# Bonus products of six units in 64x64 tiles, and a new place for a carry and two lows

## The chip, the cores and the metric

The kernel runs on one core of one Trainium2 chip. The metric is the device time of one execution in microseconds; less is better. The numbers here are medians of several executions, and one further execution was recorded by the hardware profiler.

## What is computed

The reference runs three blocks one after the other, on batch 2, 8 heads, 768 steps and head size 48 (384 channels). The first is a recurrence with decays w and a bonus u for the current step; the second and third are MLPs.

```python
for t in range(S):
    cur = np.einsum('bhd,bhe->bhde', u[None] * kt, vt)
    y[:, :, t] = np.einsum('bhd,bhde->bhe', rt, state + cur)
    state = wt[:, :, :, None] * state + np.einsum('bhd,bhe->bhde', kt, vt)
...
xk = mu_k * x + (1.0 - mu_k) * x_prev
xr = mu_r * x + (1.0 - mu_r) * x_prev
k = np.maximum(xk @ w_k, 0.0)
x = sigmoid(xr @ w_r) * (k * k @ w_v)
...
h = gelu(x @ w_in); u, v = halves of h
out = x + (u * (w_sg @ norm(v) * g_ln + b_sg)) @ w_out
```

## The kernel before

**Units and stages.** The 768 steps are cut into 6 chunks of 128. A unit is one chunk of one batch, so there are 12 units (0 to 11). Channels lie on the partitions: two heads in the two halves of 64 rows, four pairs of heads side by side. Stage s of the first MLP works on the chunk of units 2s and 2s + 1, while the attention of units 2s + 2 (called a) and 2s + 3 (called b) goes on between its tiles. The second MLP follows after all stages.

**One unit of attention.** VectorE makes the running decays: `scan_on` (forward product, L1511, its end copied to `total`, L1529), `scan_back` (backward product L1537, and `k_in` = keys times decays, L1545) and `queries` (`r_in`, L1553). TensorE then does:

- `scores` (L787, for units 0 and 1 L769): products of k_in and r_in into `ps`; VectorE masks them into `att` (L1572, for units 0 and 1 L1563).
- `keys_by_step` (L798): a transpose of k_in into `pkt`, copied by ScalarE to `k_tok` (L1195).
- `bonus` (L826): GpSimd multiplies r and k to `rkp` (`products`, L656), TensorE sums it with u over the channels of a head, and VectorE multiplies the result with v (L1584) in place in `inw`.
- `add_state` (L856): keys times values are added in the PSUM bank `pu`. For units 0 and 1 `carry` (L1609) on VectorE reads `pu` and makes the new state; later units have `add_on` (L1593) to z first and then a carry. `added_read` lets TensorE write `pu` again only when it has been read; for unit 2 that is `state_done` at 2, the count of carry(0) and carry(1).
- `from_state` (L877) and `from_half` (L901), for units 0 and 1 `from_chunk` (L917): the outputs y from the state and from the masked scores. VectorE adds the bonus (L1625, L1641). `move_last` (L927) shifts the last pair of heads of units 0 and 1.

In `outputs(un, following)` TensorE does this in the order bonus, add_state, from_state, half of from_half, scores of the following unit, the rest of from_half.

**One stage of the MLP.** Every fp32 product is split in a high and a low part, so there are three matmuls for one. Tiles of 128x512 PSUM columns go round the three banks of `dense`: gates ("r"), four key tiles (K0 to K3) and two value tiles ("v", V0 and V1), all in L950 but the first gates (L997). For key tile n ScalarE makes relu (L1277), the high part of its square k_h (L1281) and the full square sq (L1287); the low part k_l = sq - k_h is made by VectorE for tiles 0 and 1 of stage 0 (L1703) and by GpSimd otherwise (L681). There are two buffers for relu and sq, so square j waits for low j - 2. V0 reads k_l of tile n at its steps 2n and 2n + 1. The lows of the weights wv, which V0 of stage 0 reads last, are VectorE's (L432).

**What sets the order.** Each engine has one instruction stream in the order of the code: for TensorE, ScalarE and VectorE loops over the stages with a branch of their own for stages 0 and 1. Semaphores that only count up join them. SyncE issues nearly all transfers; ScalarE issues one of y of unit 3 and of unit 5 (`hand_on`). A flag that tells whether decays leave the range in which this form is exact is summed on TensorE (`flag_of`, L837) and read out by ScalarE (`flag_out`, L1224) once a stage.

## Time and profile before

| what | value |
|---|---|
| median of 3 runs | 313.51 us |
| lowest, highest | 313.47, 313.57 us |
| the profiled execution | 313.42 us |
| its span, first to last instruction | 311.7 us |
| TensorE busy | 305.7 us, 98% |
| VectorE, ScalarE, GpSimd busy | 199.6, 160.6, 110.7 us |

In the profile TensorE's matmuls are called PE, its weight loads PEld, VectorE DVE, ScalarE ACT, GpSimd POOL. A matmul's end is modelled and matmuls overlap in the pipeline, so TensorE is read by the distance from one start to the next. An fp32 matmul stands as two records. The other three engines also show starts up to 0.1 us before the end of the instruction ahead.

### The profile page before, as it was taken

What the parts mean: (1) busy time and instruction counts of PE and PEld (TensorE: products, weight loads), DVE (VectorE), ACT (ScalarE), POOL (GpSimd) and SP (SyncE); (2) the same over time, 40 slices, a digit from 0 to 9 for tenths busy, and PEclk for the clock granted to TensorE, in tenths of its full rate; (3) what the DMA queues carried; (4) which work ended last, traced back from release to release, by engine and by line L of the source; (5) the groups of instructions that cost most, each with busy time, mean ns of one, the idle gap of its engine ahead of it and who ended that gap; (6) DMA issues with size and microseconds to landing.
All of it is one profiled execution on the core that took longest, in us unless ns stands there. A gap on an engine that the chain in (4) does not pass through costs nothing.

```text
span 311.7 us, 7362 instructions
## 1 busy us (share of the span) xinstructions
PE 305.7 (98%) x2882; PEld 289.8 (93%) x2882; DVE 199.6 (64%) x348; ACT 160.6 (52%) x334; POOL 110.7 (36%) x107
## 2 busy tenths in 40 slices
PE   7999999999999999999999999999999999999996
PEld 2779899999999999999999998999999989999995
DVE  6889898977996989697151469936437265034332
ACT  6569877854676567457656937652113045311100
POOL 7540350038056416614600605741331058122310
PEclk9999999999999999999999999999999999999999
DMA  7999008117205503200051271000000300000012
GB/s 220 401 394 409 26 17 325 48 21 267 104 6 192 182 14 106 96 4 2 9 188 74 90 254 62 0 2 0 2 0 30 124 0 0 2 0 0 3 50 101
DMA packets 11177, 29.83 MB, mean 96 GB/s; under 512 B 1216, under 2 KB 5888, under 8 KB 9856
## 3 DMA queue, kind: packets, MB, share of 16 engines
q1 hardware_dynamic: 10720, 28.85, 25.3%
q8 instruction: 23, 0.38, 0.5%
q10 hardware_dynamic: 416, 0.45, 0.4%
q14 instruction: 18, 0.15, 0.1%
HBM read 26.45 MB, written 2.36 MB: 92 GB/s over the span
## 4 chain that ended last, share of the span: by engine, by line
PE 94%; DVE 3%; DMA 1%; issue 1%; ACT 0%; DVEq 0%; ACTq 0%
PE dense L950 39%; PE dense L384 5%; PE dense L383 5%; PE dense L382 5%; PE puy L384 3%; PE puy L383 3%; PE ps L383 3%; PE puy L382 3%; PE ps L382 3%; PE ps L384 3%; PE ps L787 2%; PE puy L901 2%; PE puy L877 2%; PE puy L856 2%; PE pkt L384 2%; PE pkt L383 2%
## 5 line engine op out<-in xcount | busy, mean ns | idle before, releaser
L681 POOL TENSOR_TENSOR k_l<-sq,k_h 128x512 fp32r<-128x512 f32 x22 | 29.2, 1330 | 34.2 <-ACT sq L1287 27.7
L950 PE MATMUL dense<-xkr_h,wk_h 128*128 128x256 f32 x144 | 38.5, 290 | 0.0
L950 PE MATMUL dense<-k_h,wv_h 128*128 128x256 f32 x144 | 38.4, 288 | 0.0
L950 PE MATMUL dense<-k_h,wv_l 128*128 128x256 f32 x144 | 36.6, 283 | 0.0
L950 PE MATMUL dense<-xkr_h,wk_l 128*128 128x256 f32 x144 | 36.3, 284 | 0.1
L950 PE MATMUL dense<-k_l,wv_h 128*128 128x256 f32 x144 | 33.0, 283 | 0.0
L748 POOL TENSOR_TENSOR gated_l<-gf,gated_h 128x384 fp32r<-128x384 f32 x16 | 16.2, 1012 | 46.4 <-ACT gated_h L1436 36.4
L950 PE MATMUL dense<-xkr_l,wk_h 128*128 128x256 f32 x144 | 30.4, 283 | 0.0
L1436 ACT CAST gated_h<-gf 128x384 fp32r<-128x384 f32 x16 | 8.2, 514 | 42.9 <-DVE gf L1863 42.9
L950 PEld LDWEIGHTS dense<-xkr_h,wk_h 128*128 128x128 f32 x144 | 27.6, 191 | 0.3
L950 PEld LDWEIGHTS dense<-k_h,wv_h 128*128 128x128 f32 x144 | 27.0, 192 | 0.4
L950 PEld LDWEIGHTS dense<-xkr_h,wk_l 128*128 128x128 f32 x144 | 26.8, 192 | 0.3 <-ACT wk_h L1173 0.3
L950 PEld LDWEIGHTS dense<-k_h,wv_l 128*128 128x128 f32 x144 | 26.6, 192 | 0.0
L950 PEld LDWEIGHTS dense<-k_l,wv_h 128*128 128x128 f32 x144 | 24.2, 192 | 0.0
L950 PEld LDWEIGHTS dense<-xkr_l,wk_h 128*128 128x128 f32 x144 | 23.3, 192 | 0.0
L656 POOL TENSOR_TENSOR rkp<-inw 128x512 f32<-128x512 f32 x6 | 7.7, 1288 | 40.2 <-DVE r_in L1553 23.4
L1650 DVE SCALAR_TENSOR_TENSOR xf<-X,omu,xf 128x256 f32<-128x256 f32 x36 | 17.6, 510 | 5.4 <-ACT xf L1241 5.3
L1241 ACT ACTIVATE xf<-X,par 128x256 f32<-128x256 f32 x36 | 17.5, 504 | 5.6 <-DMA X<-y 5.3
L722 POOL TENSOR_TENSOR rstd<-vare,half_neg 128x1 f32<-128x1 f32 x12 | 9.3, 773 | 29.8 <-DVE vare L1841 29.8
L1251 ACT CAST xkr_h<-xf 128x256 fp32r<-128x256 f32 x35 | 13.9, 399 | 8.3 <-DVE xf L1650 8.3
L1277 ACT ACTIVATE relu<-dense 128x512 f32<-128x512 f32 x24 | 14.2, 590 | 7.7 <-PE dense L950 7.7
L730 POOL TENSOR_TENSOR vn_l<-vf,vn_h 128x512 fp32r<-128x512 f32 x12 | 16.9, 1416 | 2.2 <-ACT vn_h L1397 2.2
(263 smaller groups left out, 901.2 us busy)
## 6 DMA issues: line engine op xcount, KB each, us to landing
inw<-in_units SPq DMA_DIRECT2D x10, 1026.5 KB, 5.0
vb<-in_vT SPq DMA_DIRECT2D x12, 384.0 KB, 7.1
wsg_raw<-in_wsgT SPq DMA_DIRECT2D x1, 2304.0 KB, 9.6
out_y<-y_out SPq DMA_DIRECT2D x12, 192.0 KB, 1.9
wk_raw<-in_moe_w_k SPq DMA_DIRECT2D x3, 512.0 KB, 11.2
wv_raw<-in_moe_w_v SPq DMA_DIRECT2D x4, 384.0 KB, 15.1
win_raw<-in_moe_w_in SPq DMA_DIRECT2D x3, 512.0 KB, 4.3
inw<-in_units SPq DMA_DIRECT2D x2, 512.0 KB, 5.3
```

Of the source, the lines that this page charges most:

```text
L382: pe.matmul(o, a_h, b_h, start=first and n == 0, stop=False, skip_group_check=True)
L383: pe.matmul(o, a_h, b_l, start=False, stop=False, skip_group_check=True)
L384: mm = pe.matmul(o, a_l, b_h, start=False, stop=last and n == len(pairs) - 1, skip_group_check=True)
L681: pool.tensor_tensor(k2_l[:, 2 * n:2 * n + 2], sq[:, j % 2].rearrange("p (g t) -> p g t", g=2), k2_h[:, 2 * n:2 * n + 2], ALU.subtract).th ...
L722: pool.tensor_tensor(rstd[:, t:t + 1], vare[:, t:t + 1], half_neg[:], ALU.pow).then_inc(rstd_done, 1)
L730: pool.tensor_tensor(vn_l[:, t], vf[:, n % 2], vn_h[:, t], ALU.subtract).then_inc(vnl_done, 1)
L748: pool.tensor_tensor(gated_l[:, x, cols], gf[:, ng % 2], gated_h[:, x, cols], ALU.subtract).then_inc(gl_done, 1)
L950: return pe.matmul(pm[bk][:, n * T:(n + 1) * T], weight[:, t, cols], inputs[:, t], start=first, stop=last, skip_group_check=True)
L1241: act.activation(batches(xf[:, kt, n]), X[:, s % 2, kt, :, 1:C + 1], ACT.Identity, scale=mu[:, n, kt:kt + 1]).then_inc(t_done, 1)
L1251: act.copy(xkr_h[:, n, kt], xf[:, kt, n]).then_inc(xh_done, 1)
L1277: act.activation(relu[:, j % 2], pm[bk][:], ACT.Relu).then_inc(m_free[bk], 1)
L1650: dve.scalar_tensor_tensor(out=batches(xf[:, kt, n]), in0=X[:, s % 2, kt, :, 0:C], scalar=omu[:, n, kt:kt + 1], in1=batches(xf[:, kt, n]), ...
```

## The change

- The bonus products of units 0 to 5 are eight matmuls of 64 rows by 64 columns instead of four of 128x128, one for each head. Their results stand in two banks, 256 columns in each: for unit 0 in the upper halves of `puy`, for unit 1 in `ps`, for units 2 and 3 in `dense` 0 and 1, for units 4 and 5 in `ps`. With the places go the waits: bonus(0) on TensorE waits for the first flag, bonus(2) for key tiles K1 and K2 to be emptied, bonus(3) for VectorE's bonus(2), bonus(4) and bonus(5) for the masks of their units, the scores of units 5 and 6 for VectorE's bonus before, V0 of stage 0 for bonus(3). The first flag place of stage 1 moves to another bank.
- Unit 1 gets its own `total` copy, and carry(1) multiplies by it in place of prod. Carry(1) is now behind bonus(2) on VectorE.
- The two key lows of VectorE in stage 0 both stand behind bonus(3); key lows 2 and 3 of GpSimd are behind its products of unit 4, which come earlier.
- On ScalarE the squares of tiles 2 and 3 stand behind both checks, K3's relu and the flag; the fills of `heads` (`all_heads`, eight 64x64 instructions) go from stage 0 to stage 1.
- GpSimd's `products` wait for their inputs or for the reciprocals instead of for the queries. In stage 1 VectorE does queries(5) behind the mask of unit 4. `move_last(0)` comes ahead of the last pair of unit 1 on TensorE.

**VectorE, stage 0, from the forward scan of unit 3 on.** The decays of unit 3, the mask of unit 2 (`att`), `k_l`, and the bonus of unit 2 (`inw<-pkt` or `inw<-dense`) stand here; `state<-puy` is carry(1). Before:

```order
L1609 TENSOR_TENSOR state<-puy,prod 128x256
L1511 SCALAR_TENSOR_TENSOR prod<-inw,one 128x516
L1525 RECIPROCAL ends<-prod 128x4
L1529 COPY total<-prod 128x4
L1572 COPY_PREDICATED att<-earlier,ps 128x768
L1703 TENSOR_TENSOR k_l<-sq,k_h 128x512
L1537 SCALAR_TENSOR_TENSOR suffix<-inw,ends 128x516
L1545 TENSOR_TENSOR k_in<-inw,suffix 128x512
L1553 TENSOR_TENSOR r_in<-inw,prod 128x512
L1584 TENSOR_TENSOR inw<-pkt,inw 128x512
L1625 TENSOR_TENSOR y_67<-puy,inw 128x128
```

Now:

```order
L1544 SCALAR_TENSOR_TENSOR prod<-inw,one 128x516 [waits total_done,rin_done,s_in0]
L1558 RECIPROCAL ends<-prod 128x4 [waits suffix_done,prod_done]
L1562 COPY total<-prod 128x4
L1605 COPY_PREDICATED att<-earlier,ps 128x768 [waits s_att,halves_done,y_mm,sc_mm]
L1570 SCALAR_TENSOR_TENSOR suffix<-inw,ends 128x516 [waits kin_done,inv_done]
L1578 TENSOR_TENSOR k_in<-inw,suffix 128x512 [waits kt_mm,sc_mm,suffix_done]
L1586 TENSOR_TENSOR r_in<-inw,prod 128x512 [waits y_mm]
L1619 TENSOR_TENSOR inw<-dense,inw 128x512 [waits c_mm]
L1644 TENSOR_TENSOR state<-puy,total 128x256 [waits u_mm,total_done]
L1660 TENSOR_TENSOR y_67<-puy,inw 128x128 [waits y_mm,bonus_done]
```

Carry(1) went from the first row, ahead of the scan, to behind the bonus of unit 2, and k_l is gone from the stretch.

**TensorE, stage 0, the outputs of unit 2.** `puy<-vb,k_tok` is add_state(2). Before:

```order
L826 MATMUL pkt<-rkp,par 128x128 [waits ktok_done,bonus_done,rkp_done,s_par]
L826 MATMUL pkt<-rkp,par 128x128 x3
L856 MATMUL puy<-vb,k_tok 64x48 [waits main_done,y_done,s_v2,state_done,ktok_done]
L856 MATMUL puy<-vb,k_tok 64x48 x7
L877 MATMUL puy<-r_in,state 64x128 [waits main_done,state_done,y_done]
L877 MATMUL puy<-r_in,state 64x128 x7
```

Now:

```order
L847 MATMUL dense<-rkp,par 64x128 [waits m_free0,m_free1,rkp_done,s_par]
L847 MATMUL dense<-rkp,par 64x128 x7
L878 MATMUL puy<-vb,k_tok 64x48 [waits main_done,y_done,s_v2,state_done,ktok_done]
L878 MATMUL puy<-vb,k_tok 64x48 x7
L899 MATMUL puy<-r_in,state 64x128 [waits main_done,state_done,y_done]
L899 MATMUL puy<-r_in,state 64x128 x7
```

The bonus has eight products in another place with other waits; add_state(2) stands where it stood and waits as before.

**GpSimd, behind the first weight lows.** `rkp` are the products of units 2 to 5, `k_l` the key lows. Before:

```order
L656 TENSOR_TENSOR rkp<-inw 128x512 [waits c_mm,rin_done,total_done]
L656 TENSOR_TENSOR rkp<-inw 128x512 [waits c_mm,rin_done]
L681 TENSOR_TENSOR k_l<-sq,k_h 128x512 [waits k2h_done,sq_done]
L656 TENSOR_TENSOR rkp<-inw 128x512 [waits c_mm,s_in1]
L681 TENSOR_TENSOR k_l<-sq,k_h 128x512 [waits k2h_done,sq_done]
L656 TENSOR_TENSOR rkp<-inw 128x512 [waits c_mm,s_in2,rin_done]
```

Now:

```order
L667 TENSOR_TENSOR rkp<-inw 128x512 [waits c_mm,s_in2,inv_done]
L667 TENSOR_TENSOR rkp<-inw 128x512 [waits c_mm,s_in0,rin_done]
L667 TENSOR_TENSOR rkp<-inw 128x512 [waits c_mm,s_in1]
L692 TENSOR_TENSOR k_l<-sq,k_h 128x512 [waits k2h_done,sq_done] x2
L667 TENSOR_TENSOR rkp<-inw 128x512 [waits c_mm,s_in2,kin_done]
```

The product of unit 2 waits for the reciprocals of unit 3 in the place of the total copy and r_in, and both key lows stand behind the product of unit 4.

The diff, with the hunks left out that only rename a place or a wait of the flag and of `last_bank`:

```diff
--- before.py
+++ after.py
@@ -217,8 +217,16 @@
 
         MOVED = range(N)
 
-        def bonus_bank(un):
-            return [py, ps[:, 1]][un] if un < N else pm[2] if un == 3 else pkt[:]
+        def bonus_place(un):
+
+
+            if un == 0:
+                return puy[:, :, STATE:2 * STATE]
+            if un in (2, 3):
+                return dense[:, 0:2, 0:STATE]
+            if un < WIDE_FROM:
+                return ps[:, :, 0:STATE]
+            return pkt[:].rearrange("p (b n) -> p b n", b=2)
 
         def score_banks(un):
 
...
@@ -647,8 +658,8 @@
 
             def products(un):
 
-                if un < 4:
-                    pool.wait_ge(rin_done, un + 1)
+                if un < 2:
+                    pool.wait_ge(s_rk[un], 16)
                 else:
                     pool.wait_ge(s_in[un % 3], 16 * (un // 3 + 1))
                 if un >= 2:
@@ -683,19 +694,19 @@
 
             pool.wait_ge(inv_done, 2)
             products(0)
+            pool.wait_ge(rin_done, 2)
             products(1)
             low_part(pool, 0, wl_done)
             for half in range(2):
                 low_half(pool, parts_of("wk")[0], half, wl_done)
-            pool.wait_ge(total_done, 2)
+            pool.wait_ge(inv_done, 4)
             products(2)
             pool.wait_ge(rin_done, 4)
             products(3)
-            key_low(0, EARLY)
             products(4)
-            for n in range(EARLY + 1, KG):
+            for n in range(EARLY, KG):
                 key_low(0, n)
-            pool.wait_ge(rin_done, 6)
+            pool.wait_ge(kin_done, 6)
             products(5)
             pool.wait_ge(y_done, 5)
             key_low(1, 0)
@@ -771,7 +782,7 @@
                     mm.then_inc(sc_mm, 1)
                     return
                 pe.wait_ge(att_done, un)
-                pe.wait_ge(bonus_done, 2)
+                pe.wait_ge(bonus_done, un if un in (5, 6) else 2)
                 pe.wait_ge(y_done, 2)
                 for g in range(PAIRS):
                     odd = g % 2
@@ -802,11 +813,18 @@
 
                 pe.wait_ge(s_par, 16)
                 pe.wait_ge(rkp_done, un + 1)
-                if un == 1:
+                if un == 0:
+                    pe.wait_ge(flag_done, 1)
+                elif un == 1:
                     pe.wait_ge(att_done, 1)
+                elif un == 2:
+                    emptied(pe, ("k", 0, KS[1][1]))
+                    emptied(pe, ("k", 0, KS[2][1]))
                 elif un == 3:
-                    emptied(pe, ("k", 0, KS[3][1]))
-                elif un:
+                    pe.wait_ge(bonus_done, 3)
+                elif un < WIDE_FROM:
+                    pe.wait_ge(att_done, un + 1)
+                else:
                     pe.wait_ge(ktok_done, states(un + 1))
                     pe.wait_ge(bonus_done, un)
                 if un >= WIDE_FROM:
@@ -821,16 +839,20 @@
                                        skip_group_check=True)
                     mm.then_inc(c_mm, 1)
                     return
-                for g in range(PAIRS):
-                    cols = slice(g * C, (g + 1) * C)
-                    mm = pe.matmul(bonus_bank(un)[:, cols], u_b[:, g], rkp[:, un % 2, cols], start=True, stop=True)
+                for n in range(PAIRS // 2):
+                    for part in range(2):
+                        g = n + part * PAIRS // 2
+                        for h in range(2):
+                            head = slice(h * SLOT, (h + 1) * SLOT)
+                            mm = pe.matmul(bonus_place(un)[slot(g, h), part, n * C:(n + 1) * C], u_b[head, g, slot(g, h)],
+                                           rkp[head, un % 2, g * C:(g + 1) * C], start=True, stop=True)
                 mm.then_inc(c_mm, 1)
 
             def flag_of(s):
 
                 pe.wait_ge(checked, N * (s + 1))
                 if s in FLAG_APART:
-                    emptied(pe, ("k", s - 1, KS[2][1]))
+                    emptied(pe, ("k", s - 1, KS[3 if s == 1 else 2][1]))
                 elif s:
                     pe.wait_ge(y_done, N * s + 1)
                     pe.wait_ge(main_done, N * s + 1)
@@ -933,8 +955,11 @@
                 bk, use = m % NM, m // NM
                 if use:
                     pe.wait_ge(m_free[bk], use)
-                if (kind, xs) == VS[1] and s + 1 in FLAG_APART:
-                    pe.wait_ge(flag_done, s + 2)
+                for flag_s in FLAG_APART:
+                    if (kind, s, xs) == flag_tile(flag_s):
+                        pe.wait_ge(flag_done, flag_s + 1)
+                if (kind, xs) == VS[0] and s == 0:
+                    pe.wait_ge(bonus_done, 4)
                 if kind == "r" and xs[0] == 0:
                     if s == 1:
                         pe.wait_ge(bonus_done, 4)
@@ -1041,8 +1066,8 @@
             add_state(0)
             scores(1)
             bonus(1)
+            move_last(0)
             from_chunk(1, last, last_mm)
-            move_last(0)
             from_chunk(1, main)
             move_last(1)
             keys_by_step(1)
...
@@ -1265,7 +1290,7 @@
                 filled(act, ("r", s, xs))
                 act.activation(steps(s, xs), by_step(pm[bk], xs), ACT.Sigmoid).then_inc(m_free[bk], 1)
 
-            def key_high(s, n, between=None):
+            def key_high(s, n, between=None, square=True):
 
                 tile = ("k", s, KS[n][1])
                 bk = MT.index(tile) % NM
@@ -1282,6 +1307,12 @@
                                ACT.Square).then_inc(k2h_done, 1)
                 if between is not None:
                     keys(between)
+                if square:
+                    key_square(s, n)
+
+            def key_square(s, n):
+                j = KG * s + n
+                act.wait_ge(k2h_done, j + 1)
                 if j >= 2:
                     key_lows(act, j - 1)
                 act.activation(sq[:, j % 2], relu[:, j % 2], ACT.Square).then_inc(sq_done, 1)
@@ -1330,13 +1361,13 @@
                     high_weight(wv[2])
                     key_high(s, 1)
                     high_weight(wv[3])
-                    key_high(s, 2, a)
+                    key_high(s, 2, a, False)
                     check(a)
                     check(b)
-                    key_high(s, 3, b)
+                    key_high(s, 3, b, False)
                     flag_out(s + 1)
-                    act.wait_ge(moved_mm, N)
-                    all_heads()
+                    key_square(s, 2)
+                    key_square(s, 3)
                     hand_on(act, b, 1)
                     carry(a)
                     carry(b)
@@ -1349,6 +1380,8 @@
                     key_high(s, 1)
                     keys(a)
                     check(b)
+                    act.wait_ge(moved_mm, N)
+                    all_heads()
                     key_high(s, 2, b)
                     carry(a)
                     key_high(s, 3)
@@ -1503,10 +1536,10 @@
                 dve.wait_ge(s_in[un % 3], 16 * (un // 3 + 1))
                 if un >= 2:
                     dve.wait_ge(rin_done, un - 1)
-                if un in (2, 3):
-                    dve.wait_ge(state_done, un - 1)
-                elif un >= 4:
-                    dve.wait_ge(total_done, un - 3)
+                if un == 2:
+                    dve.wait_ge(state_done, 1)
+                elif un >= 3:
+                    dve.wait_ge(total_done, un - 2)
                 if un:
                     dve.tensor_tensor_scan(prod[:, p].rearrange("p g t -> p (g t)"), wu[:, 0:W1 - 1],
                                            one[:, 0:W1 - 1], 1.0, ALU.mult, ALU.add).then_inc(prod_done, 1)
@@ -1523,8 +1556,8 @@
                 else:
                     dve.wait_ge(half_done, 1)
                 dve.reciprocal(ends[:, C + 1:W1:C + 1], prod[:, p, :, C]).then_inc(inv_done, 1)
-                if un >= 2 and carried(un):
-                    if un >= 6:
+                if un and carried(un):
+                    if un >= 5:
                         dve.wait_ge(state_done, states(un - 3))
                     dve.tensor_copy(total[:, un % 4], prod[:, p, :, C]).then_inc(total_done, 1)
 
@@ -1577,11 +1610,13 @@
 
             def bonus(un):
 
-                values = inw[:, un % 3, VF]
+                values = inw[:, un % 3, VF].rearrange("p (b n) -> p b n", b=2)
                 dve.wait_ge(c_mm, un + 1)
+                if un == 0:
+                    dve.wait_ge(u_mm, 1)
                 if un < 2:
                     dve.wait_ge(s_vf[un], 16)
-                dve.tensor_tensor(values, bonus_bank(un), values, ALU.mult).then_inc(bonus_done, 1)
+                dve.tensor_tensor(values, bonus_place(un), values, ALU.mult).then_inc(bonus_done, 1)
 
             added = pu[:, 0:STATE].rearrange("p (g e) -> p g e", g=PAIRS)
 
@@ -1595,11 +1630,11 @@
             def carry(un):
 
                 n = states(un)
-                if un < 2:
-                    product = prod[:, un % 2, :, C:C + 1].to_broadcast([P, PAIRS, SLOT])
+                if un:
+                    product = total[:, un % 4].unsqueeze(2).to_broadcast([P, PAIRS, SLOT])
+                    dve.wait_ge(total_done, un)
                 else:
-                    product = total[:, un % 4].unsqueeze(2).to_broadcast([P, PAIRS, SLOT])
-                    dve.wait_ge(total_done, un - 1)
+                    product = prod[:, 0, :, C:C + 1].to_broadcast([P, PAIRS, SLOT])
                 if place(un)[2]:
                     dve.wait_ge(z_done, n - N + 1)
                     dve.wait_ge(y_mm, un + 1)
@@ -1742,17 +1777,17 @@
                 a, b = 2 * s + 2, 2 * s + 3
                 if s == 0:
                     scan(a)
-                    carry(1)
                     scan_on(b)
                     mask(a)
-                    key_low(0)
                     scan_back(b)
                     queries(b)
                     bonus(a)
+                    carry(1)
                     output(a)
                     add_on(a)
                     mask(b)
                     bonus(b)
+                    key_low(0)
                     key_low(1)
                     low_part(dve, wv[0], wl2_done)
                     output(b)
@@ -1764,8 +1799,10 @@
                     mix(s + 1)
                     scan(a + 2)
                 elif s == 1:
-                    scan(b)
+                    scan_on(b)
+                    scan_back(b)
                     mask(a)
+                    queries(b)
                     bonus(a)
                     scan_on(a + 2)
                     output(a)
```

## Rows read from the trace of the kernel before

**Rows 1.** The page: busy time and share of each engine; TensorE's granted clock in 40 slices
```profile
PE 305.7 (98%) x2882; PEld 289.8 (93%) x2882; DVE 199.6 (64%) x348; ACT 160.6 (52%) x334; POOL 110.7 (36%) x107
...
PEclk9999999999999999999999999999999999999999
```

**Rows 2.** Waits of TensorE, 0 to 160 us (waiter, releaser: total, times, longest)
```profile
PE ps L787 <- issue: 0.5, 2, 0.3
```

**Rows 3.** Timeline (start, length), 13 to 20 us, TensorE and VectorE
```profile
17.37 0.94 PE L927 MATMUL puy<-y,moves 128*128 128x128 f32 x6
...
16.77 0.29 DVE L1625 TENSOR_TENSOR y<-pkt,inw 128x128 f32<-128x128 f32 x1
```

**Rows 4.** Timeline of TensorE, 35 to 47 us
```profile
35.94 0.67 PE L856 MATMUL puy<-vb,k_tok 128*64 128x48 f32 x16
...
37.86 0.90 PE L787 MATMUL ps<-r_in,k_in 64*64 64x128 f32 x32 [0.31 <-issue]
...
46.25 0.40 PE L950 MATMUL dense<-k_l,wv_h 128*128 128x256 f32 x2
```

**Rows 5.** Timeline of VectorE, 30 to 47 us
```profile
31.30 0.42 DVE L1609 TENSOR_TENSOR state<-puy,prod 128x256 f32<-128x256 f32 x1
31.84 1.24 DVE L1511 TENSOR_TENSOR_SCAN prod<-inw,one 128x516 f32<-128x516 f32 x1
...
34.24 1.05 DVE L1703 TENSOR_TENSOR k_l<-sq,k_h 128x512 fp32r<-128x512 f32 x1
35.21 1.22 DVE L1537 TENSOR_TENSOR_SCAN suffix<-inw,ends 128x516 f32<-128x516 f32 x1
...
37.08 0.68 DVE L1553 TENSOR_TENSOR r_in<-inw,prod 128x512 f32<-128x512 f32 x1
37.68 0.68 DVE L1584 TENSOR_TENSOR inw<-pkt,inw 128x512 f32<-128x512 f32 x1
...
41.77 0.68 DVE L1703 TENSOR_TENSOR k_l<-sq,k_h 128x512 fp32r<-128x512 f32 x1
42.37 0.95 DVE L432 TENSOR_TENSOR wv_l<-wv_raw,wv_h 128x768 fp32r<-128x768 f32 x1
...
44.25 2.79 DVE L432 TENSOR_TENSOR wv_l<-wv_raw,wv_h 128x768 fp32r<-128x768 f32 x3
```

**Rows 6.** Timeline of GpSimd, 30 to 47 us
```profile
33.43 1.31 POOL L656 TENSOR_TENSOR rkp<-inw 128x512 f32<-128x512 f32 x1 [14.31 <-DVE total L1529]
...
43.19 1.30 POOL L681 TENSOR_TENSOR k_l<-sq,k_h 128x512 fp32r<-128x512 f32 x1 [1.55 <-ACT sq L1287]
```

**Rows 7.** Timeline of VectorE and of GpSimd, 120 to 127 us
```profile
123.34 0.69 DVE L1545 TENSOR_TENSOR k_in<-inw,suffix 128x512 f32<-128x512 f32 x1
123.95 1.79 DVE L1553 TENSOR_TENSOR r_in<-inw,prod 128x512 f32<-128x512 f32 x1
...
123.50 1.69 POOL L681 TENSOR_TENSOR k_l<-sq,k_h 128x512 fp32r<-128x512 f32 x1 [1.29 <-ACT sq L1287]
```

**Rows 8.** Timeline of TensorE, 62 to 73 us, and one row of VectorE
```profile
62.89 1.06 PE L826 MATMUL pkt<-rkp,par 128*128 128x128 f32 x8
63.88 0.67 PE L856 MATMUL puy<-vb,k_tok 128*64 128x48 f32 x16
...
65.30 0.85 PE L787 MATMUL ps<-r_in,k_in 64*64 64x128 f32 x32
...
69.27 1.16 PE L826 MATMUL pkt<-rkp,par 128*128 128x128 f32 x8
70.36 0.67 PE L877 MATMUL puy<-r_in,state 64*64 64x128 f32 x16
70.84 0.52 PE L901 MATMUL puy<-att,vb 64*64 64x128 f32 x16
...
72.28 0.85 PE L787 MATMUL ps<-r_in,k_in 64*64 64x64 f32 x32
...
71.05 0.68 DVE L1584 TENSOR_TENSOR inw<-pkt,inw 128x512 f32<-128x512 f32 x1
```

8 lines of the change are left out of this document (5 added, 3 removed).

## The prediction

> **What bounds the kernel now.** I read the page first. TensorE is busy for 98% of the span and its granted clock stands at 1.0, its 2.4 GHz level, in all 40 slices [rows 1]; the next engine, VectorE, is at 64%. The waits of TensorE over the first 160 us, read next, hold little; the one that matters here is the wait of the score products (L787), 0.5 us in two places [rows 2]. So the kernel is a chain of TensorE work: what TensorE loses or gains in the attention part moves the end by as much, if no other engine is late. The edits lie in the first 80 us, so I walked the timelines of the engines there, and asked at each wait which engine comes last.
>
> **The start (units 0 and 1).** The end of this part is set by VectorE, not by the bonus products. TensorE puts the move of unit 1 at 17.37, though the y that it reads ended at 16.77 + 0.29 = 17.06 [rows 3]. In the new order the move of unit 0 comes ahead, and the shorter bonus frees TensorE, so the move starts when y is there. VectorE has a total copy more (about 0.1 us). I take 17.16 instead of 17.37: **-0.21**. Bounds: 0 (the wk_h cast or another step holds the mixes) and -0.31 (no delay by the copy).
>
> **Unit 2: the new wait.** Adding the state of unit 2 (L856, at 35.94 before [rows 4]) overwrites the PSUM bank that carry(1) reads, so it waits for state_done 2, which is carry(1). Before, VectorE does carry(1) at 31.30, and the add starts at 35.94 with the state long ready. Now carry(1) stands behind bonus(2), and bonus(2) behind the queries of unit 3. The working, in times of the old trace:
> - Before, bonus(2) starts on VectorE at 37.68 [rows 5]. Ahead of it go carry(1), 31.84 - 31.30 = 0.54, and the first key low, 35.21 - 34.24 = 0.97. So it starts at 36.17.
> - The carry follows 0.60 later (pitch of a 128x512 product, 37.08 to 37.68) and takes 0.42: ready at 37.19.
> - GpSimd's product of unit 2 (33.43, 1.31 long [rows 6]) now waits for the reciprocal and starts at about 32.83; it ends at 34.14. VectorE's backward scan would now be issued at 34.24 - 0.54 = 33.70. Both read two operands in SBUF. Such a pair does not overlap [rows 7]: GpSimd's low, issued at 123.50 in the middle of k_in, takes 1.69 instead of 1.28 to 1.30, and the r_in issued at 123.95 takes 1.79 instead of 0.68. GpSimd lets go some 0.14 before its shown end. So the scan loses 34.00 - 33.70 = 0.3, and the carry is ready at 37.50.
> - With 0.10 for the signal (r_in ends 37.76, L787 starts 37.86) the add starts at 37.60. From the same step of unit 4 to its next score products it takes 65.30 - 63.88 = 1.42 where nothing waits [rows 8]. The score products of unit 3 start at 39.02, before at 37.86 [rows 4]: **+1.16**.
>
> The shorter bonus(2) and the 0.31 us wait for r_in of unit 3, which both go, are inside this number: TensorE stands still for about 2 us between bonus(2) and the add. Behind it the outputs of unit 2, the mask of unit 3 and the value products follow as before, VectorE-bound, so that the shorter bonus(3) is worth nothing. Bounds of this step: +0.5 (no block by GpSimd, and VectorE's steps closer) and +1.5.
>
> **The value products of stage 0.** Let D be the delay just found. The two key lows of VectorE now stand behind bonus(3): the first at 41.77 + D, the second at 42.37 + D, the first wv low at 42.97 + D, ending at 43.92 + D [rows 5]. The third square waits for the first key low. So GpSimd's third low, issued at 43.19 + D as the fourth was before [rows 6], meets the running wv low, gets through at about 43.80 and ends at 45.10 + D. The next wv low of VectorE, at 44.25 before, comes at 44.85 + D, one key low later; it waits until 44.96 and holds until about 45.8; only then runs GpSimd's fourth low, 1.28 long: 47.07 + D. TensorE wants it at 46.25 + D [rows 4]. With the signal that is **+0.9**. The last of the three wv lows waits in turn for GpSimd (44.85 + 2.79 + 1.1 = 48.7 + D), but TensorE reads it only in its second pass over the tile, which begins later by the same stop. Bounds: 0 (the lows find free places) and +2.7 (VectorE's three wv lows all go first, 44.85 + 2.79 + 1.30 - 46.25).
>
> **Units 4 and 5.** A bonus of 4 fp32 products of 128x128 takes 63.88 - 62.89 = 0.99 after a key tile and 70.36 - 69.27 = 1.09 ahead of the state products [rows 8]. No row has a bonus in 64x64 tiles; the nearest is from_state (L877), 8 products of 64x64 over 128 columns into two banks, 70.84 - 70.36 = 0.48; I take 0.49. Unit 5 saves 1.09 - 0.49 = 0.60. Unit 4 goes from 128x128 to 64x64 and to 128x64, one change of shape more and with dearer ends; I take 0.13 off: 0.37. Together **-0.97**. Bounds: -0.4 and -1.1. The Trainium skill, TensorEngine Tiling (Array Packing), Key Properties, speaks against this edit: a change of tiling mode drains the engine. By it alone, with no price given there, unit 4 might save nothing, and the sum would stand 0.37 higher, at 314.9. The trace agrees only in part: from_state comes behind another shape and still takes 0.48 [rows 8].
>
> **Score products of unit 6.** They now also wait for bonus(5), whose place they overwrite. VectorE ends it at 71.05 + 0.68 = 71.73, ready for TensorE at 71.83; TensorE comes 0.60 earlier than 72.28 [rows 8], at 71.68: **+0.15**. Behind a late bonus(5) would stand only the same block.
>
> **At nothing:** all_heads in stage 1 (ScalarE has idle time behind the third key tile there, in which it waits for a transpose; without that cover its eight small copies would hold up a square), the checks ahead of the third square (the square waits for VectorE's low anyway), the flags' new place, bonus(4) waiting for its mask and queries(5) behind that mask (VectorE's mask now goes ahead of the queries, and is due before TensorE's last key tile ends), GpSimd's product of unit 5, issued earlier. The first value tile now waits for bonus(3) too, which VectorE has done when it begins its key low at 41.77 + D. The mixes of stage 1 start later on VectorE by about what TensorE is late, so the gates find them as before.
>
> **Sum:** -0.21 + 1.16 + 0.90 - 0.97 + 0.15 = +1.03. The profiled execution took 313.42 us (span 311.7), 0.09 under the median 313.51 of the runs. So 314.45 for a profiled execution, **314.5 us** as a median. A measurement of this kernel can tell some 0.2% (0.63 us) from no change: 312.88 to 314.14 is "same".
>
> **Rivals.**
> - *The block on the lows is hidden* (the 0.9 falls away, the wait for the carry stays). For it: one GpSimd low has to meet two VectorE lows at the right moment, a matter of tenths. Against: the trace shows just this sequence elsewhere [rows 7]. Time: 314.5 - 0.9 = 313.6, same. Chance 0.25.
> - *Faster:* TensorE's saved time reaches the end. This needs the carry ready before TensorE asks, at about 35.5 (35.94 less the shorter part of the bonus), 2 us sooner than I find. Then the score products of unit 3 gain what the old wait and the shorter bonus give, 0.3 + 0.5 = 0.8, in place of the 1.16: 314.5 - 1.16 - 0.8 = 312.5, and 311.6 if the lows are hidden too. For it: TensorE is the bound everywhere else, and VectorE has 1.5 us less ahead of r_in of unit 3. Against: the order of instructions puts bonus(2), which itself needs r_in of unit 3 done, ahead of the carry. Chance 0.20.
> - *The three wv lows win the pair each time:* stall 2.7 instead of 0.9, 316.3, slower. It decides if VectorE's back-to-back lows leave GpSimd no gap; the trace speaks against it [rows 7]. Chance 0.07.
> - The forecast: 0.48, its own range 314.0 to 315.1 by the smaller bounds.
>
> **Numbers.** The range, 312.3 to 315.2, leaves out half of the faster case and the heaviest one, under 2 in 10. Slower by over 0.2%: 0.43 of the forecast's 0.48 and the heavy case, 0.50. Same: 0.30. Faster: 0.20.
>
> **What would show it.** Right: TensorE idle about 2 us ahead of the adding of unit 2, ended by VectorE's carry (state); a second stop of nearly 1 us inside the first value tile, ended by GpSimd's k_l, which takes over 1.7 us; bonuses of 0.5 us; score products of unit 6 within 0.2 us of bonus(5). Wrong: the unit 2 outputs following the bonus without a gap, or the first value tile running through; a fall of the granted clock behind the 2 us stop would be a cost that I count at nothing; behind TensorE's stops of up to 0.3 us [rows 2] it stays at 1.0 [rows 1].

## Result and profile after

The changed kernel took 316.51 us in the median of four runs, the kernel before 313.54 beside it: ratio 1.0095, 95% interval 1.0053 to 1.0137. It is slower, as forecast, but by 3.0 us instead of 1.0, and its median lies outside the range of 312.3 to 315.2. The four runs lie at two levels: 315.60 and 315.62 with a mean granted clock of 0.999, 317.41 and 317.52 with 0.995. The profiled execution is one of the lower level (315.60, span 313.9), and against the 313.42 of the one before it is +2.2 us. From the page:

```profile
PE 304.1 (97%) x2930; PEld 286.9 (91%) x2930; DVE 199.0 (63%) x349; ACT 163.2 (52%) x334; POOL 113.6 (36%) x107
...
PEclk9999999999999999999999999999999999999999
```

From the waits of the first 160 us (waiter, releaser: total, times, longest):

```profile
PE puy L878 <- issue: 1.9, 1, 1.9
```

TensorE has 48 matmul records more than in [rows 1] (24 products, two records each) and is busy 1.6 us less; one wait of 1.9 us is new. Matmuls are counted by records from here on. The timeline of TensorE in stage 0 (start, length) has it ahead of the adding of unit 2 (L878, L856 in [rows 4]):

```profile
34.75 0.67 PE L847 MATMUL dense<-rkp,par 64*64 64x128 f32 x16
37.31 0.67 PE L878 MATMUL puy<-vb,k_tok 128*64 128x48 f32 x16 [1.89 <-issue]
...
38.73 0.85 PE L798 MATMUL ps<-r_in,k_in 64*64 64x128 f32 x32
...
42.26 0.76 PE L923 MATMUL puy<-att,vb 64*64 64x128 f32 x16 [0.28 <-DVE att L1605]
...
48.01 0.47 PE L975 MATMUL dense<-k_l,wv_h 128*128 128x256 f32 x2 [0.60 <-POOL k_l L692]
```

VectorE and GpSimd, timelines of 33 to 50 us:

```profile
33.41 1.54 DVE L1570 TENSOR_TENSOR_SCAN suffix<-inw,ends 128x516 f32<-128x516 f32 x1
...
36.19 0.69 DVE L1619 TENSOR_TENSOR inw<-dense,inw 128x512 f32<-128x512 f32 x1
36.79 0.41 DVE L1644 TENSOR_TENSOR state<-puy,total 128x256 f32<-128x256 f32 x1
...
42.58 1.29 DVE L1738 TENSOR_TENSOR k_l<-sq,k_h 128x512 fp32r<-128x512 f32 x2
43.78 0.97 DVE L443 TENSOR_TENSOR wv_l<-wv_raw,wv_h 128x768 fp32r<-128x768 f32 x1
...
45.65 3.90 DVE L443 TENSOR_TENSOR wv_l<-wv_raw,wv_h 128x768 fp32r<-128x768 f32 x3
```

```profile
32.53 1.33 POOL L667 TENSOR_TENSOR rkp<-inw 128x512 f32<-128x512 f32 x1 [13.16 <-DVE ends L1558]
...
44.08 3.78 POOL L692 TENSOR_TENSOR k_l<-sq,k_h 128x512 fp32r<-128x512 f32 x2 [5.22 <-ACT sq L1318]
```

The carry (L1644) ends at 37.20 and TensorE's adding starts at 37.31. The score products of unit 3 stand at 38.73 instead of 37.86. GpSimd's two lows take 3.78 us together (one took 1.30 in [rows 6]) while VectorE's three wv lows take 3.90 (2.79 before, [rows 5]); TensorE is there for the last at 47.25 and starts it at 48.01. Then stage 1, TensorE's timeline from 64 to 78 us:

```profile
64.81 0.67 PE L847 MATMUL ps<-rkp,par 64*64 64x128 f32 x16
65.40 0.67 PE L878 MATMUL puy<-vb,k_tok 128*64 128x48 f32 x16
...
70.80 0.67 PE L847 MATMUL ps<-rkp,par 64*64 64x128 f32 x16
71.28 0.62 PE L899 MATMUL puy<-r_in,state 64*64 64x128 f32 x16
...
73.52 0.90 PE L798 MATMUL ps<-r_in,k_in 64*64 64x128 f32 x32 [0.19 <-DVE inw L1619]
...
76.36 0.28 PE L975 MATMUL dense<-k_l,wv_h 128*128 128x256 f32 x1
77.27 0.39 PE L975 MATMUL dense<-k_l,wv_h 128*128 128x256 f32 x1 [0.62 <-issue]
77.49 0.28 PE L975 MATMUL dense<-k_h,wv_h 128*128 128x256 f32 x1
```

The bonuses of units 4 and 5 take 0.59 and 0.48 from start to start, as against 0.99 and 1.09 in [rows 8]. The last three rows hold what no step of the prediction had: inside a value tile, where matmuls otherwise start 0.12 us apart, the next one starts 0.90 us after the one before, 0.78 late; the code has no wait there. The shift against the kernel before, row by row, is -0.30 at the first gates, +0.87 at the scores of unit 3, +1.01 at the first value tile, +1.76 at its last low, +1.24 at the scores of unit 6, +2.15 behind the stop at 77.27, and +2.2 at the end.

Three things are therefore to be explained: the two stops in stage 0, the stop at 77.27, and the 1.9 us by which the upper level of the runs lies above the traced one.

### The profile page after: what moved, and what is told of

Same layout as the page of the kernel before. It is cut to its first block, busy times and chain, and to the rows that moved or that the text cites. A ratio compares the mean times of both kernels' runs of the same rounds, so it can differ in the third digit from the quotient of the medians.

```text
span 313.9 us, 7462 instructions
## 1 busy us (share of the span) xinstructions
PE 304.1 (97%) x2930; PEld 286.9 (91%) x2930; DVE 199.0 (63%) x349; ACT 163.2 (52%) x334; POOL 113.6 (36%) x107
## 4 chain that ended last, share of the span: by engine, by line
PE 89%; DVE 5%; issue 2%; DMA 2%; ACT 0%; DVEq 0%; ACTq 0%; SPq 0%
PE dense L975 38%; PE dense L395 5%; PE dense L394 5%; PE dense L393 5%; PE puy L395 3%; PE puy L394 3%; PE ps L394 3%; PE ps L393 3%; PE ps L395 3%; PE puy L393 3%; PE ps L798 2%; PE puy L923 2%; PE puy L899 2%; PE pkt L395 2%; PE pkt L394 2%
## 5 line engine op out<-in xcount | busy, mean ns | idle before, releaser
L692 POOL TENSOR_TENSOR k_l<-sq,k_h 128x512 fp32r<-128x512 f32 x22 | 31.5, 1437 | 37.3 <-ACT sq L1318 30.4
L1318 ACT ACTIVATE sq<-relu 128x512 f32<-128x512 f32 x24 | 15.2, 633 | 4.9 <-POOL k_l L692 2.2
```

The costliest lines, as they stand in the source:

```text
L692: pool.tensor_tensor(k2_l[:, 2 * n:2 * n + 2], sq[:, j % 2].rearrange("p (g t) -> p g t", g=2), k2_h[:, 2 * n:2 * n + 2], ALU.subtract).th ...
L1318: act.activation(sq[:, j % 2], relu[:, j % 2], ACT.Square).then_inc(sq_done, 1)
```

## Experiments

Fourteen kernels, in the order in which the text takes up their questions. "Before" is the median of the kernel before, run beside each on the same chip; it differs by up to 0.3 us from row to row, so kernels of different rows are best compared by their distance from it.

| kernel | median (lowest to highest), us | before | ratio, 95% interval |
|---|---|---|---|
| e1_carry | 314.00 (313.66 to 314.23) | 313.66 | 1.0010 (1.0001 to 1.0019) |
| e2_low | 316.40 (315.78 to 317.19) | 313.66 | 1.0097 (1.0078 to 1.0115) |
| e3_both | 313.68 (313.15 to 313.98) | 313.66 | 0.9999 (0.9990 to 1.0008) |
| e4_only45 | 313.39 (313.14 to 313.73) | 313.66 | 0.9990 (0.9981 to 0.9999) |
| e5_split | 317.86 (317.76 to 318.11) | 313.81 | 1.0132 (1.0117 to 1.0146) |
| e6_fewer | 312.60 (312.29 to 312.75) | 313.81 | 0.9959 (0.9946 to 0.9971) |
| e7_latecarry | 315.52 (315.40 to 316.89) | 313.81 | 1.0061 (1.0046 to 1.0076) |
| e8_again | 315.66 (315.41 to 316.12) | 313.81 | 1.0064 (1.0051 to 1.0077) |
| e9_pad | 317.47 (316.26 to 318.56) | 313.55 | 1.0123 (1.0095 to 1.0152) |
| e10_hold | 312.71 (312.39 to 313.39) | 313.55 | 0.9976 (0.9966 to 0.9986) |
| e11_lowsfirst | 313.61 (313.26 to 314.12) | 313.55 | 1.0002 (0.9992 to 1.0011) |
| e12_all | 313.59 (312.81 to 314.01) | 313.72 | 0.9994 (0.9984 to 1.0003) |
| e13_fewer11 | 313.16 (312.97 to 314.00) | 313.68 | 0.9988 (0.9979 to 0.9997) |
| e14_hold2 | 313.92 (313.45 to 314.75) | 313.68 | 1.0010 (1.0001 to 1.0020) |

### The stops in stage 0

**e1_carry**, one VectorE step of the changed kernel put back:

```
                     scan(a)
+                    carry(1)
                     scan_on(b)
...
                     bonus(a)
-                    carry(1)
                     output(a)
```

> The changed kernel with one VectorE step put back: the carry of unit 1 right behind the first scan of unit 2, ahead of the bonus of unit 2. Theory (TensorE's 1.9 us stop ahead of the adding of unit 2 is the wait for this carry): the stop vanishes, the score products of unit 3 start 1.2 to 1.5 us earlier than the 38.73 of the changed kernel, and the time falls from 315.6 to about 314.3. Since I think that the second level of the changed kernel (317.5, mean clock 0.995) needs that 2 us stop, all its runs should be at one level. Rival (the stop is set by GpSimd's product of unit 2, which blocks the backward scan): the carry's place is worth under 0.3 us. Second rival (the two levels have nothing to do with the stop): some runs stand 1.9 us above the others again.

The stop went: in TensorE's timeline the adding of unit 2 follows its bonus at once, and the scores of unit 3 stand at 36.98, 1.75 us earlier than in the changed kernel.

```profile
34.97 0.67 PE L847 MATMUL dense<-rkp,par 64*64 64x128 f32 x16
35.56 0.67 PE L878 MATMUL puy<-vb,k_tok 128*64 128x48 f32 x16
36.16 0.67 PE L899 MATMUL puy<-r_in,state 64*64 64x128 f32 x16
36.65 0.52 PE L923 MATMUL puy<-att,vb 64*64 64x128 f32 x16
36.98 0.85 PE L798 MATMUL ps<-r_in,k_in 64*64 64x128 f32 x32
```

All 11 runs lie within 0.6 us. The carry's place is worth 1.6 us at the lower level (315.6 to 314.0).

**e2_low** puts only `key_low(0)` back ahead of `scan_back(b)`, the carry stays late. **e3_both** puts back both.

> The changed kernel with VectorE's first key low of stage 0 put back ahead of the backward scan of unit 3; the carry of unit 1 stays late. Theory (the stop inside the first value tile is the wait for GpSimd's fourth low, blocked by VectorE's wv lows since two key lows stand behind the bonus of unit 3): that stop of 0.6 goes, but the low takes about 1.0 us of VectorE ahead of the carry of unit 1, so the stop ahead of the adding of unit 2 grows from 1.9 to some 2.9 us: 315.6 - 0.75 + 1.0 = 315.8, with the two levels still there. Rival (the low is hidden beside GpSimd's work): 314.9. Rival (the low's place does not matter): 316.6, the stop in the value tile still 0.6.

> The changed kernel with both VectorE steps put back (carry of unit 1 and first key low). Theory: both stops go; what is left against the kernel before is the earlier start (-0.3), the shorter bonuses of units 4 and 5 (-0.95), the later score products of unit 6 (+0.33), and the stop of 0.8 between two matmuls in the value tile of stage 1 if that belongs to the TensorE program: 313.4 - 0.9 = 312.5 without that stop, 313.3 with it. One level only. Rival (the changed GpSimd and ScalarE order is what costs): 314.3 or more, with the stops still in the trace.

e2_low came out as the theory has it: the wait in the first value tile is gone, the one ahead of the adding of unit 2 is 2.48 instead of 1.89, and the runs are 315.8 (two) and 317.0 to 317.2 (two). e3_both has neither stop, but the wait of 0.35 us ahead of the scores of unit 3, which the kernel before has too ([rows 4]) and e1_carry has not, is back. What is left over against 312.5 is the stop in stage 1 (1.17 from start to start in its trace), and 313.68 is near the 313.3 that goes with it.

**e11_lowsfirst** asks whether it is the *block* that makes GpSimd's low late. The key lows stay late, but VectorE waits:

```
+                    dve.wait_ge(k2l_done, KG - EARLY)
                     for j in wv[1:]:
                         low_part(dve, j, wl2_done)
```

> The changed kernel with the carry of unit 1 put back, the two key lows still late, and VectorE's second to fourth wv low of stage 0 held until GpSimd's two key lows are done. Theory (the stop of 0.66 us in the first value tile is the block of GpSimd's fourth low by these wv lows): GpSimd's fourth low takes 1.3 us instead of about 2.5 for it alone (the two together 3.78 now), it is ready by 45.6, and the stop ahead of that k_l falls to 0.2 us or less. In return the wv lows come 1.3 us later or less, and TensorE may wait up to 0.6 us for them in the second pass of the tile. Time 314.0 less 0 to 0.5: 313.5 to 314.0. Rival (the third square on ScalarE is late, no block): the low is ready no earlier, and the time is 314.0 or more.

GpSimd's lows in e1_carry and in e11_lowsfirst, from the two timelines:

```profile
42.33 3.78 POOL L692 TENSOR_TENSOR k_l<-sq,k_h 128x512 fp32r<-128x512 f32 x2 [2.91 <-ACT sq L1318]
```

```profile
42.29 3.08 POOL L692 TENSOR_TENSOR k_l<-sq,k_h 128x512 fp32r<-128x512 f32 x2 [2.93 <-ACT sq L1318]
...
45.40 2.70 DVE L443 TENSOR_TENSOR wv_l<-wv_raw,wv_h 128x768 fp32r<-128x768 f32 x3 [1.44 <-POOL k_l L692]
```

Issued at the same time, they end 0.7 us sooner when the second wv low keeps away; of the wait of TensorE (0.66 in e1_carry) 0.13 is left, one of 0.16 for a wv low is new, and the kernel is 0.3 us faster (0.34 over the kernel before in e1_carry, 0.06 in e11). Nothing else was changed, so the block is shown. What is left of it (3.08, not twice 1.28) fits the first wv low, which still runs from 41.99 to 42.96 when the third key low is issued at 42.29.

### The smaller bonuses alone

**e4_only45** is the kernel before with `bonus(4)` and `bonus(5)` in 64x64 tiles over `ps[:, 0]` and `ps[:, 1]`, and `scores(5)`, `scores(6)` waiting for them.

> The kernel before with only the bonuses of units 4 and 5 in 64x64 tiles over the two score banks (and the score products of units 5 and 6 waiting for them). Theory: the products take 0.5 to 0.6 us instead of 0.99 and 1.09 (-0.95 together), the score products of unit 6 wait 0.2 to 0.3 us for the bonus of unit 5: 313.5 - 0.65 = 312.9. If the stop of 0.8 in the value tile of stage 1 belongs to the added TensorE instructions of the smaller tiles, it may show here too, perhaps at another place: 313.6. Rival (the change of tile shape drains TensorE so that 64x64 is worth nothing): 313.5 with bonuses of 0.9 or more.

The products took 0.59 and 0.49, as in the changed kernel. Its timeline also shows both of the costs that stand behind the new place:

```profile
63.70 0.67 PE L832 MATMUL ps<-rkp,par 64*64 64x128 f32 x16 [0.15 <-DVE att L1584]
64.29 0.67 PE L868 MATMUL puy<-vb,k_tok 128*64 128x48 f32 x16
...
69.69 0.67 PE L832 MATMUL ps<-rkp,par 64*64 64x128 f32 x16
70.18 0.62 PE L889 MATMUL puy<-r_in,state 64*64 64x128 f32 x16
...
72.42 0.79 PE L787 MATMUL ps<-r_in,k_in 64*64 64x128 f32 x27 [0.19 <-issue]
```

The bonus of unit 4 waits for its mask (in the old VectorE order the mask stands behind the queries), the scores of unit 6 for the bonus of unit 5. Of the 0.97 us, 0.27 reach the median. (The trace is of the slowest of its 11 runs, 313.73.) The edit is worth having, though little by itself.

### The stop between two matmuls

In the six kernels that have the changed TensorE program and the loads as they were (the changed kernel, e1 to e3, e8, e11) the stop stands between the 949th and the 950th matmul, wherever that is in time; in the kernel before and in e4_only45 (48 and 32 matmuls fewer) there is none. **e5_split** adds the instructions without the tiles (each product cut into two of 64 columns), **e6_fewer** takes 32 of them out of e3_both:

```
+                if un < 4:
+                    for g in range(PAIRS):
+                        to = bonus_place(un)[:, g // 2, (g % 2) * C:(g % 2 + 1) * C]
+                        mm = pe.matmul(to, u_b[:, g], rkp[:, un % 2, g * C:(g + 1) * C], start=True, stop=True)
+                    mm.then_inc(c_mm, 1)
+                    return
```

> The kernel before with each bonus product of units 0 to 5 cut into two halves of 64 columns: 128x128 tiles and places as before, but 48 TensorE matmuls (with their weight loads) more, as many as the 64x64 tiles add, at the same places of the program. Theory (the stop of 0.8 to 1.05 us in the value tile of stage 1 stands at TensorE's 950th matmul in every kernel with the added instructions, because there the next 16 KB of TensorE code is wanted, whose fetch comes only when the transfer of unit 6 is nearly through): the stop shows here too, between the 949th and the 950th matmul, at about 75 to 77 us, ended by issue, with no 64x64 tile in a bonus. The bonuses themselves get up to 0.2 us longer each. Time 314.3 to 315.0. Rival (the stop comes from another edit: banks, flags, all_heads, GpSimd's order): no such stop, and 313.5 to 313.9.

> The kernel with both VectorE steps put back, and the bonuses of units 0 to 3 in 128x128 tiles again (in the new places, the order of everything else unchanged): 32 TensorE matmuls fewer. Theory of the code fetch: the 950th matmul now stands some 4 us later in the program, well behind the fetch, so the stop at 74.5 goes: 313.7 - 1.0 = 312.7, with up to 0.3 us back for the longer bonuses of units 0 and 1: 312.7 to 313.0. Rival (the stop has another cause in the new order of the changed kernel): it stays, 313.7 to 314.0.

e6_fewer did as expected (312.60, no stop). e5_split did not: no stop, and 4.05 us lost, since a product of 128x64 costs TensorE as much as one of 128x128. From its start to the next group the bonus of unit 2 took 1.83 us in e5 (16 records) and 0.99 in the kernel before (8 records), that of unit 5 1.93 and 1.09. It refuted the bare form of the theory, that the count alone decides. The records of the DMA queues carry what was missing. The page of the profile has a queue that brings instructions, the same in every kernel (packets, MB, share):

```profile
q8 instruction: 23, 0.38, 0.5%
```

These are 23 transfers of 16 KB. It doesn't say for which engine; that it is TensorE's code is read from what follows. The transfer that matters is late or early by where the load of unit 7 stands (the expectations of e5 call it unit 6's; it is unit 7's, into unit 4's buffer), and from its end to the restart of TensorE it is nearly always the same time:

| kernel | load of unit 7 issued | code transfer | TensorE at the boundary | goes on | after the transfer's end |
|---|---|---|---|---|---|
| after | 70.30 | 74.90 to 75.81 | 76.49 | 77.27 | 1.46 |
| e1_carry | 68.54 | 73.27 to 74.17 | 74.73 | 75.78 | 1.61 |
| e3_both | 68.39 | 73.23 to 74.13 | 74.60 | 75.65 | 1.52 |
| e9_pad | 71.91 | 76.38 to 77.28 | 78.10 | 78.88 | 1.60 |
| e6_fewer | 68.14 | 73.32 to 74.23 | 78.0 | no stop | |
| before | 68.77 | 73.97 to 74.88 | 80.7 | no stop | |
| e5_split | 72.33 | 72.80 to 73.67 | 79.6 | no stop | |
| e10_hold | 69.89 | 69.84 to 71.03 | 74.2 | no stop | |

The boundary is the 950th matmul, in e9_pad the 918th, in e6_fewer and the kernel before the ones at the same number of instructions. Counted over weight loads, matmuls and waits, 1985 recorded instructions of TensorE stand ahead of the stop in all seven traces that have it, e9_pad's among them.

In six of the rows the transfer starts when the load's 1 MB is nearly through, 4.5 to 5.2 us behind its issue; in e5 and e10 it gets in ahead of the data. In e5 TensorE comes so late, 5.9 us behind the transfer's end, that even a late transfer would have stopped it by 0.4 us at most (by the other rows it would go on at 79.3 to 80.0). What starts a transfer isn't shown.

Two transfers of 8 KB in another instruction queue fall near the stop too, but TensorE restarts anywhere from 0.1 to 0.7 us behind them, and in e10 they come 0.8 us after it has passed the boundary, so they aren't the cause.

Two kernels test the account from both sides. **e9_pad** is e6_fewer with waits on a semaphore long set. There are 128 of them in the code, and since two stand in one instruction they make 64 instructions (269 such records of TensorE instead of 205). **e10_hold** is e3_both with TensorE's program untouched and one wait of SyncE more:

```
+            for _ in range(40):
+                pe.wait_ge(s_idle, 1)
...
+                for _ in range(88):
+                    pe.wait_ge(s_idle, 1)
```

```
                     sp.wait_ge(checked, un - 2)
+                if un == 7:
+                    sp.wait_ge(kin_done, 7)
                 sp.dma_start(inw[:, un % 3], units[:, un * UNIT:(un + 1) * UNIT]).then_inc(s_in[un % 3], 16)
```

> The kernel with the bonuses of units 0 to 3 in 128x128 tiles (the one without the stop), with 64 TensorE instructions more that do nothing: waits on a semaphore that is long set, 20 ahead of the first score products and 44 ahead of the first gates. They bring TensorE's instruction count ahead of the value tile of stage 1 back to that of the kernel with both VectorE steps put back, and touch no tile, bank, order or wait. They cost up to 0.05 us each, about 1.0 to 2.3 us at the start. Theory of the code fetch (the stop sits where a fixed number of TensorE instructions has been read, and ends some 1.5 us behind the end of a fetch that comes when the load of unit 7 is nearly through): a stop of 0.8 to 1.2 us comes back, now between the 917th and the 918th matmul, ended by issue, at the same place of the value tile as in the other kernels; 312.6 + 1.3 + 1.0 = 314.9. Rival (the tiles, places or waits of units 0 to 3 make the stop): none, 313.9.

> The kernel with both VectorE steps put back, and SyncE holding the load of unit 7 back until VectorE's k_in of unit 6 is done, about 1.8 us later than at present (68.4). TensorE's program is unchanged, instruction for instruction. Theory (the fetch of the code wanted at the 950th matmul queues behind this load): the fetch now starts ahead of the load, at about 69 to 71 instead of 73.2, and the stop of 1.05 us in the value tile of stage 1 goes: 313.7 - 1.0 = 312.7. Rival (the fetch is late for another reason, TensorE's position alone): the stop stays and the time is 313.7, or 313.7 and more where the later load makes unit 7 late.

The timeline of TensorE in e9_pad, at its 917th and 918th matmul, and that of e10_hold at its 949th and 950th:

```profile
77.98 0.28 PE L983 MATMUL dense<-k_l,wv_h 128*128 128x256 f32 x1
78.88 0.39 PE L983 MATMUL dense<-k_l,wv_h 128*128 128x256 f32 x1 [0.62 <-issue]
```

```profile
74.11 0.40 PE L977 MATMUL dense<-k_l,wv_h 128*128 128x256 f32 x2
74.34 0.28 PE L977 MATMUL dense<-k_h,wv_h 128*128 128x256 f32 x1
```

Instructions that compute nothing bring the stop back, at the matmul named beforehand; moving a transfer of another queue takes it away and gives 0.9 us (313.68 to 312.71, which is 0.02 over and 0.84 under the kernel before). So the stop is TensorE waiting for its own code, and what it costs depends on the number of instructions ahead of it and on the loads. (The total of e9_pad, 317.47 where 314.9 was expected, is no measure of the stop: its added waits made TensorE stand 3.4 us ahead of the first gates instead of 0.5, and the clock was at half for some 3 us behind that.)

**e12_all** joins e11_lowsfirst and the hold; **e14_hold2** holds the load until `bonus_done` 6; **e13_fewer11** is e11_lowsfirst with the 128x128 bonuses of e6_fewer.

> The changed kernel with three steps mended and its late key lows kept: the carry of unit 1 early, VectorE's second to fourth wv low behind GpSimd's two key lows, and the load of unit 7 held until k_in of unit 6. From the kernel with the first two (313.6, stop of 0.9 at the 950th matmul) the hold should take the stop: 313.6 - 0.8 = 312.8, and 0.2 less where the held load also keeps VectorE's lows and scans free: 312.6 to 312.9, 0.2 to 0.3% under the kernel before. Rival (with less standing still ahead of it, TensorE reaches the boundary sooner and the held load no longer lets the fetch ahead): a stop of 0.5 us or more stays, 313.3 or more.

> The previous combination (carry early, wv lows behind GpSimd's key lows, all bonuses in 64x64) with the load of unit 7 held longer: until VectorE's bonus of unit 5 is done, at about 71.4, instead of k_in of unit 6 at 70.2. Theory (fetch and load race at 70.2): the fetch is always ahead, no stop, one level, 312.8 to 313.0. Where unit 7 comes late for it (its scan is due some 8 us later, the load takes 5), nothing. Rival (no race): runs at 312.9 and at 313.9 as before.

> The changed kernel with the carry of unit 1 early, the wv lows behind GpSimd's key lows, the bonuses of units 0 to 3 in 128x128 tiles (32 TensorE matmuls fewer) and no hold of the load of unit 7. Theory (fetch behind the load, boundary moved behind it): no stop in the value tile of stage 1, one level of runs, 312.4 to 312.9. Rival (the levels 1 us apart of the held kernels come from elsewhere, such as the late key lows or the wv lows behind GpSimd): runs at 312.8 and at 313.8.

None of the three traces has the stop in stage 1. But e12_all ran at 312.8 to 312.9 four times and at 313.6 to 314.0 seven times, its only trace is of the lower kind, and the longer hold did not end this: e14_hold2 spreads from 313.45 to 314.75. e10_hold has it too, with six runs at 312.4 to 312.8 and three at 313.1 to 313.4. e14's trace falls behind e12_all's by 0.3 us at 85 us and 0.7 at 99. With one trace of each this only suggests that a late load costs something else further on. The longer hold speaks against a race between code and load as the cause of e12's levels; what the cause is stays open. e13_fewer11 has most runs at 313.0 to 313.4 and a ratio of 0.9988, where e6_fewer, which differs from it only by the early key low and by wv lows that don't wait, has 0.9959; so e6's order is the better one. **e6_fewer is the kernel to keep**: 1.2 us under the kernel before, and all of its five runs lie under the lowest of that kernel beside them (313.45).

### The upper level and the clock

**e7_latecarry** is the kernel before with the late carry (and its total copy) alone; **e8_again** is the changed kernel once more.

> The kernel before with one edit alone: the carry of unit 1 (with the total copy that it then needs) behind the bonus of unit 2 on VectorE. VectorE's first key low stays where it was, ahead of that. Theory: TensorE stops for 2 to 2.5 us ahead of the adding of unit 2; the score products of unit 3 come 1.5 to 2 us later than 37.86, and the end moves by the same: 315.0 to 315.6 in the runs that keep the clock. And in some runs the granted clock falls behind the stop (mean clock 0.995), which adds 1.3 to 1.9 us more: 316.5 to 317.3. Rival (the clock's fall belongs to the smaller tiles or to the later stops): one level only. Rival (the late carry is hidden without GpSimd's new order): 313.8.

> The changed kernel once more, for how often its second level comes: two levels, 315.6 to 316.0 with mean clock 0.999 and 317.2 to 317.6 with mean clock 0.995, each in some of the runs; no run between. Rival: the second level belonged to the first chip alone, and all runs lie at one level.

e7_latecarry ran four times at 315.40 to 315.54 and twice at 316.64 and 316.89, the latter with a mean clock of 0.995, and its trace is of the slower kind. The waits and the clock in it, from TensorE's timeline and from the table of stretches (PE, PEld, DVE, ACT, POOL busy, then the granted clock):

```profile
38.53 0.67 PE L856 MATMUL puy<-vb,k_tok 128*64 128x48 f32 x16 [2.23 <-issue]
...
40.11 1.53 PE L787 MATMUL ps<-r_in,k_in 64*64 64x128 f32 x32
```

```profile
36.00:38.50 2.50, 0.30 (x3) 0.11 (x1) 2.40 (x5) 2.34 (x5) 0.87 (x1) 1.00 0.01 3
38.50:40.00 1.50, 1.47 (x47) 1.44 (x50) 0.00 (x0) 1.43 (x4) 1.50 (x2) 0.93 0.00 0
40.00:41.00 1.00, 1.00 (x35) 1.00 (x31) 0.00 (x0) 0.00 (x0) 1.00 (x2) 0.50 0.09 16
41.00:42.00 1.00, 1.00 (x32) 1.00 (x25) 0.00 (x0) 0.00 (x0) 0.36 (x1) 0.50 0.00 0
42.00:43.00 1.00, 1.00 (x14) 0.78 (x6) 0.56 (x2) 0.00 (x0) 0.00 (x0) 0.50 0.00 0
```

TensorE stands 2.2 us, works on at 1.0, and from about 40 to 43 us has the 1.2 GHz level: the score products take 1.53 instead of 0.85 to 0.90. That is the 1.3 us by which these runs lie above the others. One edit, with 128x128 tiles, makes both levels, so the fall belongs to the stop. Counting all runs: of the 19 with a stop of 1.9 to 2.5 us in stage 0 (changed kernel twice, e2, e7) six have the upper level, at 0.994 or 0.995; of the 94 with none (e1, e3, e4, e5, e6, e10 to e14) none has a mean clock under 0.998. e9_pad, with its stop of 3.4 us, has 0.995 or less in three of four. The changed kernel run again (e8_again) never showed the upper level in five runs, so its "each in some of the runs" failed, and the 316.51 is a mixture: the same kernel gave 315.66 there, which is a ratio of 1.0064. What decides in which executions the clock falls stays open.

## Why the prediction was wrong in size

By its own steps:

- **Start, -0.21.** -0.30 in the profiles, but kernels that share this code differ by 0.5 us at the first gates (19.80 to 20.29 in the changed kernel, e8, e1 and e3), so it can't be told from nothing.
- **The wait for the carry, +1.16.** +1.17 (scores of unit 3 from -0.30 to +0.87). The steps on the way hold too: the backward scan took 1.54 (1.23 elsewhere, as it starts at 33.41 with GpSimd's product running to 33.86), the carry was ready at 37.20 (forecast 37.50, less the 0.21 of the start, 37.29), the stop was 1.9. e1 and e7 confirm the cause from both sides.
- **The blocked low, +0.90.** +0.75 by the trace, and 0.14 more between: the half products of unit 3, which waited for the mask, took longer. e11 shows the mechanism.
- **Units 4 and 5, -0.97.** -0.31 to -0.40 and -0.61. The 0.13 taken off for unit 4, which no row gave, came out as 0.11 (0.59 against unit 5's 0.48). The page that spoke against the edit (TensorEngine Tiling (Array Packing), Key Properties, in the Trainium skill) fits as far as this difference goes; a drain that would eat the gain isn't in the trace.
- **Scores of unit 6, +0.15.** +0.32. VectorE ended the bonus at 73.26 and TensorE started at 73.52, 0.26 behind it where 0.10 was reckoned; mis-sized by 0.2.
- **Sum at the first matmul of stage 1's value tile:** +1.29 by the trace (74.35 against 73.06), +1.03 forecast.
- **"At nothing".** This is the step that failed, twice. The 48 added TensorE instructions (and as many weight loads) were counted by their time only; that they also move the place where the next code is wanted was not asked, and it cost 0.78 (76.49 to 77.27). And "a fall of the granted clock behind the 2 us stop" was named and given no price. The reason given was a row with stops of 0.3 us (the same trace has one of 0.5 ahead of the first gates), which says nothing of 2 us. It cost 1.9 us in two of the four runs, and so half of that in the median. By the rule used for every other step, it needed a bound from the other side. With the code stop the top of the range, 315.2, would have been 316.0; with the clock's 1.3 to 1.9 (e7 and the changed kernel) in its place it would have been 316.5 to 317.1, and the median is 316.51. Without the code stop the runs of the lower level, 315.6, would lie at some 314.8, near the forecast.

Of the rivals, "the block is hidden" and "faster" fell at once; "the three wv lows win" gave 316.3, close to the median, but by luck: its reason didn't occur, as the low was 0.75 late, not 2.7.

What the change was worth, split by the runs: late carry 1.6 us and, in six of 19 runs, 1.3 to 1.9 more; late key lows 0.3 (e1 to e3), which is the block that e11 takes away by another edit (0.3); the code stop 0.9 (e3 to e10); the smaller bonuses of units 4 and 5 give up to 1.0 back, of which e4 alone kept 0.27.

## What to carry to other kernels

Where TensorE is the bound, an instruction costs its time and also moves every later code boundary, as e9_pad shows. If a stop "issue" with no semaphore stands between two equal matmuls, look for the code transfer of that engine ahead of it and for the large load that it came behind. Here 32 matmuls fewer, or that load 1.5 us later, took it away; an earlier load wasn't tried. Before moving an engine's step behind another, ask which bank it frees: here a 0.4 us product moved by 5.5 us (31.30 to 36.79) made TensorE stand for 2. And any stop of TensorE of some 2 us should get a second price, for a stretch at half clock in part of the runs. When a kernel's runs fall into levels, compare level with level; a median over four runs said 0.95% here and 0.64% the next time.
